# The second gate's scores as eight more columns of the first expert layer's w2

**Profile.** The page is one execution under the profiler, slowest core; times in us unless marked ns, Lnnn a source line. Parts: engine busy times, 40 slices in busy tenths (PEclk is TensorE's granted clock), DMA queues, the critical chain, the costliest instruction groups (busy, mean ns, idle before and its releaser), DMA issues. The chain is left out here.

```text
span 2030.8 us, 37881 instructions
## 1 busy us (share of the span) xinstructions
PE 1463.6 (72%) x11570; PEld 1178.9 (58%) x11571; DVE 1180.7 (58%) x2940; ACT 661.9 (33%) x779; POOL 559.9 (28%) x599
## 2 busy tenths in 40 slices
PE   2669789221222222759999999994569999999997
PEld 0223357211111111748888888893338999999996
DVE  0124323567666665946666666665966666666663
ACT  0111112456900000023335555553114444444442
POOL 1000000003910000023334555543123444444442
PEclk8779989555555555569999999997779999999999
DMA  9745466787600000021111222222001111111100
GB/s 184 248 181 186 161 206 219 243 295 241 220 0 0 0 0 3 0 68 43 41 40 62 82 83 84 83 78 71 10 19 40 47 49 43 44 44 43 47 29 4
DMA packets 79259, 179.62 MB, mean 88 GB/s; under 512 B 11263, under 2 KB 46742, under 8 KB 77394
## 3 DMA queue, kind: packets, MB, share of 16 engines
q1 hardware_dynamic: 61666, 132.38, 19.8%
q0 software_dynamic: 17536, 46.48, 7.7%
HBM read 129.27 MB, written 53.74 MB: 90 GB/s over the span
## 5 line engine op out<-in xcount | busy, mean ns | idle before, releaser
L1268 PE MATMUL two_psh<-two_xT,up_high 128*128 128x256 f16 x1472 | 361.8, 275 | 0.9 <-DVE two_xT L1425 0.9
L1285 PE MATMUL two_psy<-down_high,two_hT 128*128 x1472 | 360.6, 273 | 0.8 <-DVE two_hT L1416 0.8
L1285 PE MATMUL one_psy<-down_high,one_hT 128*128 (+1 forms) x1280 | 319.3, 272 | 0.0
L1268 PE MATMUL one_psh<-one_xT,up_high 128*128 128x256 f16 x1280 | 314.5, 276 | 0.8 <-DVE one_xT L1425 0.8
L618 PE MATMUL greedy_psx<-greedy_reached,greedy_best_open 128*88 128x77 bf16 (+1 forms) x672 | 67.6, 272 | 228.9 <-DVE greedy_reached L685 228.9
L1016 POOL TENSOR_TENSOR up_low<-scaled,up_high 128x1024 f16<-128x1024 f32 (+1 forms) x32 | 69.4, 2170 | 520.2 <-ACT up_high L1011 520.2
L1268 PE MATMUL two_psh<-two_xT,up_low 128*128 128x256 f16 x736 | 202.7, 275 | 0.0
L1285 PE MATMUL two_psy<-down_low,two_hT 128*128 x736 | 200.9, 273 | 0.0
L618 PEld LDWEIGHTS greedy_psx<-greedy_reached,greedy_best_open 128*88 128x88 bf16 x672 | 55.5, 186 | 236.8 <-DVE greedy_reached L685 236.8
L1268 PE MATMUL one_psh<-one_xT,up_low 128*128 128x256 f16 x640 | 176.4, 276 | 0.0
L1285 PE MATMUL one_psy<-down_low,one_hT 128*128 (+1 forms) x640 | 174.5, 273 | 0.0
(11 more groups left out here) (273 smaller groups left out, 2965.0 us busy)
## 6 DMA issues: line engine op xcount, KB each, us to landing
stage<-in_moe_w SPq DMA_DIRECT2D x64, 1024.0 KB, 5.0
zr<-z_scratch SPq DMA_DIRECT2D x20, 512.0 KB, 3.8
u_scratch<-ut SPq DMA_DIRECT2D x20, 512.0 KB, 2.8
z_scratch<-zt SPq DMA_DIRECT2D x21, 480.0 KB
uc<-u_scratch SPq DMA_DIRECT2D x21, 480.0 KB
xt<-in_x SPq DMA_DIRECT2D x21, 468.0 KB
y_scratch<-yt SPq DMA_DIRECT2D x21, 468.0 KB
filt_r<-in_filt_r POOLq DMA_DIRECT2D x4, 640.0 KB, 19.7
```

Of the source, the lines that this page charges most:

```text
L1268: last = nc.tensor.matmul(psh[:, j, :], weights.up[a][:, bass.ds(e, 1), k * F + j * P:k * F + (j + 1) * P].rearrange("p o f -> p (o f)"), ...
L1285: last = nc.tensor.matmul(psy[:, q, 0:D], hT[s][:, a, j, q * P:(q + 1) * P], weights.down[b][:, bass.ds(e, 1), j, :], start=(j == 0 and n ...
```

**Timings so far.**

- median of three runs: 2033.84 us (2029.17 to 2035.25)
- the profiled execution: its own time, span: 2032.57 us, 2030.8 us
- TensorE busy: 1463.6 us (72%)
- VectorE busy: 1180.7 us (58%)
- ScalarE busy: 661.9 us (33%)
- GpSimd busy: 559.9 us (28%)

**Reference program.**

```python
y  = irfft(rfft(x, axis=1) * filt, n=S, axis=1).reshape(N, D)          # N 9984, D 256
# first experts: pairs (token, expert) in order of falling logit; cap N // E for each expert
for idx in argsort(-(y @ w_gate).flatten()):
    tok, e = idx // E, idx % E
    if assigned[tok] < 0 and counts[e] < cap: assigned[tok] = e; counts[e] += 1
x2[mask_e] = relu(y[mask_e] @ w1[e]) @ w2[e]                            # E 8, F 1024
# second experts: gate on the first experts' output
xn = x2 / (norm(x2) + 1e-6);  en = expert_emb / (norm(expert_emb) + 1e-6)
logits = xn @ en.T / tau
expert = argmax(logits);  weight = max(softmax(logits))
out[mask2_e] = weight * (relu(x2[mask2_e] @ v1[e]) @ v2[e])
```

**Change tried.** The scores are y times the embeddings, and y is the hidden layer times w2, so w2 times the embeddings makes them directly. This product (1024 x 8 for each expert) is computed on TensorE in fp32, from a transposed copy of w2 that comes as one more input, two experts after each of the last four greedy phases. ScalarE and GpSimd scale it and split it into fp16 parts, which stand as columns 256 to 263 of the tables of w2. In the first pass the second product is 264 columns wide; VectorE scales all of them, and GpSimd copies the last eight into the score table. turn_y, yT_copy, score and score_copy are gone. The embeddings are normed ahead of the greedy stage instead of ahead of the pass.

```diff
-        self.down = [sb(f"down_{n}", [P, E, F // P, D], F16) for n in ("high", "low")]
+        self.down = [sb(f"down_{n}", [P, E, F // P, D + E], F16) for n in ("high", "low")]
...
-            with pe.Fori(SCALED_AFTER, E - 1) as i:
+            with pe.Fori(SCALED_AFTER, GATED_AFTER) as i:
                 phase(i)
+            with pe.Fori(GATED_AFTER, E - 1) as i:
+                phase(i)
+                for s in range(2):
+                    weights.gate_products(pe, 2 * (i - GATED_AFTER) + s, s, gate_w, psq)
...
+    def turned_loads(self, sp, turned):
+        for e in range(E):
+            if e < 2:
+                sp.wait_ge(self.stage_scaled, 2 * 2 * E)
+            else:
+                sp.wait_ge(self.gate_made, e - 1)
+            n = self.scans + 2 * E + e
+            sp.dma_start(self.stage[n % 2][:, :].rearrange("p (k f) -> p k f", k=2),
+                         turned[e].rearrange("(k p) f -> p k f", p=P)).then_inc(self.stage_in[n % 2], 16)
+
+    def gate_products(self, pe, e, s, gate_w, out):
+        pe.wait_ge(self.stage_in[s], 16 * ((self.scans + 2 * E) // 2 + e // 2 + 1))
+        for j in range(F // P):
+            for k in range(2):
+                last = self.nc.tensor.matmul(out[:, bass.ds(e, 1), j, :].rearrange("p o e -> p (o e)"),
+                                             self.stage[s][:, k * F + j * P:k * F + (j + 1) * P], gate_w[:, k, :],
+                                             start=(k == 0), stop=(k == 1))
+        last.then_inc(self.gate_made, 1)
+
+    def gate_high(self, act, out):
+        act.wait_ge(self.gate_made, E)
+        c = 2 * 2 * E
+        act.wait_ge(self.low_done, c)
+        self.nc.scalar.activation(self.scaled[0][:, 0:E * F // P * E], out[:, :, :, :].rearrange("p e j g -> p (e j g)"), ACT.Copy,
+                                  scale=self.factor(0, 1)).then_inc(self.gate_scaled, 1)
+        act.wait_ge(self.gate_scaled, 1)
+        self.nc.scalar.copy(self.gate_place(0), self.gate_part()).then_inc(self.gate_scaled, 1)
+
+    def gate_low(self, pool):
+        pool.wait_ge(self.gate_scaled, 2)
+        self.nc.gpsimd.tensor_tensor(self.gate_place(1), self.gate_part(), self.gate_place(0), ALU.subtract).then_inc(self.gate_scaled, 1)
+        pool.wait_ge(self.gate_scaled, 3)
...
+                if gate:
+                    nc.gpsimd.tensor_copy(gate[0][:, :, bass.ds(Q * t, Q)], yr[s][:, :, D:W].rearrange("p q e -> p e q")).then_inc(kept, 1)
...
-                        last = nc.tensor.matmul(psy[:, q, 0:D], hT[s][:, a, j, q * P:(q + 1) * P], weights.down[b][:, bass.ds(e, 1), j, :],
+                        last = nc.tensor.matmul(psy[:, q, 0:W], hT[s][:, a, j, q * P:(q + 1) * P], weights.down[b][:, bass.ds(e, 1), j, 0:W],
...
-                V.tensor_scalar(yr[s][:, q, :], psy[:, q, 0:D], final[:, bass.ds(Q * t + q, 1)], None, ALU.mult).then_inc(y_ready, 1)
+                    dve.wait_ge(kept, t - 1)
+                V.tensor_scalar(yr[s][:, q, :], psy[:, q, 0:W], final[:, bass.ds(Q * t + q, 1)], None, ALU.mult).then_inc(y_ready, 1)
...
+        prepare_gate(nc, ins["moe2_expert_emb"], ins["ident"], gate_w)
+        greedy_owner(nc, lg, ins, owner, weights, gate_w)
         slot_table(nc, "first", owner, NCOL, T1, ins["shift1"], token_plus, [], ins["tri"], ins["iota"], table1, idx1, None)
-        prepare_gate(nc, ins["moe2_expert_emb"], ins["ident"], gate_w)
```

More of the change, by code:

```diff
@@ L531, in restart, with greedy_owner @@
         self.n = 0
-def greedy_owner(nc, lg, ins, owner, weights):
+def greedy_owner(nc, lg, ins, owner, weights, gate_w):
     C, J = NCOL, RADIX - 1
@@ L572, in greedy_owner @@
         pss = ctx.enter_context(nc.psum_tensor("greedy_pss", [P, 4, E], F32))
+        psq = ctx.enter_context(nc.psum_tensor("greedy_psq", [P, E, F // P, E], F32))
         summed, largest, rooted = sem("summed"), sem("largest"), sem("rooted")
@@ L586, in greedy_owner @@
         SCALED_AFTER = 2
+        GATED_AFTER = E - 1 - E // 2
         @block.sync
@@ L595, in _ @@
             weights.split_loads(sp, 0)
+            weights.turned_loads(sp, ins["moe_w2_turned"])
         @block.scalar
@@ L603, in _ @@
             weights.split_high(act, 0)
+            weights.gate_high(act, psq)
         @block.gpsimd
@@ L607, in _ @@
             weights.split_low(pool, 0)
+            weights.gate_low(pool)
         @block.tensor
@@ L949, in __init__ @@
         self.stage_scaled, self.scales_ok = sem("stage_scaled"), sem("scales_ok")
+        self.gate_made, self.gate_scaled = sem("gate_made"), sem("gate_scaled")
         self.rounds = rounds_
@@ L978, in place @@
     def place(self, e, k, part):
[L980 to L984, removed]
+        if k < 2:
+            half = self.up[part][:, bass.ds(e, 1), k * F:(k + 1) * F]
+            return half.rearrange("p o (k d) -> p (o k) d", d=D)
+        js = slice((k - 2) * F // D, (k - 1) * F // D)
+        return self.down[part][:, bass.ds(e, 1), js, 0:D].rearrange("p o k d -> p (o k) d")
     def factor(self, round_, m):
@@ L990, in before, with gate_part, gate_place @@
     def before(self, round_):
-        return self.scans + 2 * E * round_
+        return self.scans + (2 * E + E) * round_
+    def turned_loads(self, sp, turned):
[27 more added lines that the diff above has]
+        pool.wait_ge(self.gate_scaled, 3)
+    def gate_part(self):
+        return self.scaled[0][:, 0:E * F // P * E].rearrange("p (k g) -> p k g", g=E)
+    def gate_place(self, part):
+        return self.down[part][:, :, :, D:D + E].rearrange("p e k g -> p (e k) g")
     def split_loads(self, sp, round_, start=0, stop=2 * E):
@@ L1010, in high @@
         act.wait_ge(self.stage_scaled, c + 1)
-        self.nc.scalar.copy(self.place(e, k, 0), self.scaled[k % 2][:, :]).then_inc(self.high_done, 1)
+        self.nc.scalar.copy(self.place(e, k, 0), self.scaled[k % 2][:, :].rearrange("p (k d) -> p k d", d=D)).then_inc(self.high_done, 1)
     def low(self, pool, round_, e, k):
@@ L1015, in low @@
         pool.wait_ge(self.high_done, c + 1)
-        self.nc.gpsimd.tensor_tensor(self.place(e, k, 1), self.scaled[k % 2][:, :], self.place(e, k, 0),
+        self.nc.gpsimd.tensor_tensor(self.place(e, k, 1), self.scaled[k % 2][:, :].rearrange("p (k d) -> p k d", d=D), self.place(e, k, 0),
                                      ALU.subtract).then_inc(self.low_done, 1)
@@ L1078, in _, with experts_pass @@
             last.then_inc(turned, 1)
-def experts_pass(nc, name, src, dst, weights, round_, pairs, idx, experts, ident_sb, ident16, scale=None, gate=None, refill=False):
+def experts_pass(nc, name, src, dst, weights, round_, pairs, idx, experts, ident16, scale=None, gate=None, refill=False):
     NT, Q = pairs, 2
@@ L1105, in experts_pass @@
         hT = [sb(f"hT{s}", [P, 2, F // P, PAIR], F16) for s in range(2)]
-        yr = [sb(f"yr{s}", [P, Q, D]) for s in range(2)]
+        W = D + E if gate else D
+        yr = [sb(f"yr{s}", [P, Q, W]) for s in range(2)]
         psh, psy = ps("psh", [P, F // P, PAIR]), ps("psy", [P, Q, 512])
@@ L1109, in experts_pass @@
         if gate:
[L1110 to L1113, removed]
+            sqj = sb("sqj", [P, D])
         x_in = [sem(f"x_in{s}") for s in range(2)]
@@ L1120, in experts_pass @@
         down_done, y_ready = sem("down_done"), sem("y_ready")
-        y_turned, yT_ready = sem("y_turned"), sem("yT_ready")
-        scored, kept, squared, final_ok = sem("scored"), sem("kept"), sem("squared"), sem("final_scale")
+        kept, squared, final_ok = sem("kept"), sem("squared"), sem("final_scale")
         inverted = sem("inverted")
@@ L1199, in scatter @@
                 for q in range(Q):
-                    nc.gpsimd.indirect_dma_start(dst, bass.IndirectOffsetOnAxis(sidx[s][:, q:q + 1], 0), yr[s][:, q, :], None,
+                    nc.gpsimd.indirect_dma_start(dst, bass.IndirectOffsetOnAxis(sidx[s][:, q:q + 1], 0), yr[s][:, q, 0:D], None,
                                                  bounds_check=last_row, oob_is_err=False).then_inc(y_out[s], 16)
@@ L1289, in down @@
                         yield
[L1291 to L1310, removed]
             def body(p, s, chunk):
@@ L1330, in body @@
                                     fetch(p + 1)
[L1331 to L1336, removed]
             pipelined(pe, body)
@@ L1442, in y_copy @@
                 if gate and later(p, s, 2):
-                    dve.wait_ge(y_turned, Q * (t - 2) + q + 1)
-                V.tensor_scalar(yr[s][:, q, :], psy[:, q, 0:D], final[:, bass.ds(Q * t + q, 1)], None, ALU.mult).then_inc(y_ready, 1)
+                    dve.wait_ge(kept, t - 1)
+                V.tensor_scalar(yr[s][:, q, :], psy[:, q, 0:W], final[:, bass.ds(Q * t + q, 1)], None, ALU.mult).then_inc(y_ready, 1)
                 if gate:
                     dve.wait_ge(y_ready, Q * t + q + 1)
-                    V.scalar_tensor_tensor(sqj[:, :], yr[s][:, q, :], 1.0, yr[s][:, q, :], ALU.mult, ALU.mult,
```

(20 more changed lines are left out.)

**Outcome.** The edit saved 2.3% of the run time.

The median fell from 2032.16 us (four runs, 2029.17 to 2035.25) to 1984.68 us (four runs, 1982.20 to 1988.37): 47.5 us less; the ratio is 0.9768, with a 95% interval of 0.9754 to 0.9783. The profiled execution after took 1984.26 us with a span of 1982.4 us, 48.3 us shorter than the span before.

A forecast was written before the change was run, and what follows sets the result against it. The prediction took TensorE to bound the first expert pass. From 2033.8 us it took 56 for the tiles and 1 for the drain, and added 7 paid back in the greedy stage: 1984 us, range 1973 to 1996.

The forecast's parts named there:

- TensorE bounds the first pass, and its gate work was the gain: First expert pass: TensorE, 98.7% busy at full clock, sets the pace; the gate costs it about 1.57 us a tile.
- The price of a tile: First pass: 12.47 us a tile falls to some 11.06 us, with 0.16 us added for eight columns in 48 products.
- Times 40 tiles: First pass: 40 tiles give back 1.41 us each, 56 us in all.
- its drain: End of the first pass: the drain loses its turn and score, saving about 1 us.
- No other engine takes over: First pass: VectorE loses two copies per half tile, GpSimd gains one small copy and stays near two thirds busy.
- The payback in the greedy stage: Last four selection phases: 64 fp32 records each; about 2 us lost in each of three, 7 at most after the last.

**Why the prediction was right.**

The kernel became faster because TensorE, which paces the first pass, lost the turns and score matmuls of the gate: a tile takes 11.1 us instead of 12.5, and the pass 48.7 us less.

**TensorE bounds the first pass, and its gate work was the gain: right, and it is the main cause.** With the turns and score matmuls put back on TensorE alone, with none of VectorE's copies, TensorE was 100% busy, the first pass went from 427.0 to 469.5 us and the kernel from 1984.7 to 2036.1 us, against 2033.1 us of the kernel before beside it (some 6 us of this lie ahead of the pass and have no known cause). The gain of 48.7 us in the pass divides by the runs like this, if the parts add up: 42.5 us for TensorE's turns and scores; minus 5.7 us for the eight columns (measured by taking them out of the product); and 48.7 - 42.5 + 5.7 = 11.9 us that are left for the waits between VectorE's copy and the scores and whatever else went with them. That remainder wasn't run by itself. In front of the scores the trace before has, from 960 to 1370 us, 4.5 us in which TensorE's matmuls stood idle and 10.1 us in which its weight loads did; how much of the 11.9 us that makes is not shown.

**The price of a tile: right.** The prediction set 12.47 us before, 1.57 us for the gate, 0.16 us for the columns, 11.06 us after. After, 940 records in 100 us, at 104 a tile, give 11.06 us, and the eight columns cost 5.7 us in 40 tiles, 0.14 us each.

**Times 40 tiles: this term was too large.** The prediction took 40 x 1.41 = 56 us for the pass and 1 us for its drain, the stretch after the last x copy. Together they were 48.7 + 2.1 = 50.8 us, what 36 tiles bring at 1.41 us. While the pipeline fills, TensorE carries no gate work, as no y exists yet: the first four steps from x copy to x copy took 39.2 us before and 39.0 us after. While it drains, TensorE waits for others (3.8 of 10 us busy from 1390 us on before the change), so work taken away there shortens little.

**"No other engine takes over": right in the outcome, but by little.** VectorE's busy share in the stretch from 1100 us rose from 69% to 79%, and with its two copies per half tile put back alone the kernel took 2004.6 us: TensorE fell to 96% busy and waited for VectorE's split of x. Had the change freed TensorE and left the copies, up to 20 of the 48 us would have been lost. The prediction took the loss of the copies for a side gain; it was a condition of the full gain.

**The payback in the greedy stage: right in size, wrong in place.** The prediction feared about 2 us in each of three phases and up to 7 us after the last, 13 us at most, and counted 7 us without saying what it left out. Measured were none in the phases (56.9 us before and after) and 4.7 us after the last. One fp32 record took 0.216 us (13.82 us for 64), not 0.25, at the low granted clock of 0.50, so the burst fits, with 0.2 us to spare, into the time in which VectorE works alone. With the columns not made, the step from the owners to their first use fell from 10.9 to 5.8 us.

**The sum.** Forecast were -56 - 1 + 7 = -50 us; by stages it was -50.8 + 4.7 - 2.2 = -48.3 us, where the last term is the rest of the span: the moved norming of the embeddings (-0.8) and a third phase that waits for weights (-1.6), neither of which the prediction priced, and 0.1 us at the end. The gain in the pass was 6 us too large, the payback 2 us too large, and 2 us of gain came unpriced. That the forecast of 1984 us lies within 1 us of the 1984.7 measured is partly luck: these errors nearly cancel, and it was counted from 2033.8 us, where the four runs have 2032.2. The range held for the right reason.

**What to carry to other kernels.**

Where one engine is busy nearly all the time (98.7% here) and a twin stage runs without the extra work, the difference between the two prices that work, waits included; multiply by the tiles of the steady part, not by all. When a change speeds up the pacing engine, look at the next engine's round at the new pace: here only the removal of both the TensorE work and the copies behind it gave the full gain. New work is free in a loop only as far as it fits into the time in which the others don't need the engine (here with 0.2 us to spare), and it costs at the loop's end, where a barrier waits for it (4.7 us here).

**What the runs showed of the hardware.**

VectorE's sum of squares, which reads y from SBUF twice, gets longer when it meets GpSimd's subtraction, which splits the refilled weights. It takes 0.42 us alone; in the timeline of the kernel after, VectorE's line first, it begins just ahead of GpSimd's subtraction and ends after it:

```profile
1342.12 2.52 DVE L1470 SCALAR_TENSOR_TENSOR one_sqj<-one_yr 128x256 f32<-128x256 f32 x1
1342.21 2.13 POOL L1067 TENSOR_TENSOR up_low<-scaled,up_high 128x1024 f16<-128x1024 f32 x1
```

That is 2.52 us instead of 0.42. The tile view shows the spread (ns, min/median/max), first before, then after:

```profile
L1447 DVE SCALAR_TENSOR_TENSOR one_sqj<-one_yr x80: 424/425/1023, 911.3 to 1392.2; 128x256 f32<-128x256 f32 x80
```

```profile
L1470 DVE SCALAR_TENSOR_TENSOR one_sqj<-one_yr x80: 424/426/2517, 913.1 to 1342.1; 128x256 f32<-128x256 f32 x80
```

After, 54 of the 80 did not overlap with a subtraction and took 0.42 to 0.43 us; of the 26 that did, all but one, which overlapped by 0.02 us, took 0.80 to 2.52 us. VectorE's scaling of y, which reads its tile from PSUM, kept its 0.49 us where it overlapped. The Trainium skill (GPSIMD Engine Reference, section "Specifications") lists GpSimd's SBUF interfaces as shared with VectorE, with contention for VectorE instructions that have two SBUF inputs; the trace agrees. It is the main reason why VectorE's share rose to 79% with fewer instructions: from 1100 to 1300 us the sum of squares took 0.81 us in the mean, against 0.42 us before, where none of them met a subtraction in that stretch. That is 15.5 us more in these 200 us, while the lost copies saved 18.8 us; most of the rest comes with the faster pace, as more tiles fall into the stretch.
